# Attention with two feed-forward blocks on one core: a new start for head 0, second weights loaded and split piece by piece, and 44 unread products

## The chip, the cores and the metric

The kernel runs on one core of a Trainium2 chip. Five engines work side by side, each on its own list of instructions: TensorE (PE, products and transposes into PSUM), VectorE (DVE), ScalarE (ACT), GpSimd (POOL) and SyncE (SP, which here issues all DMA transfers). They are kept in order by semaphores. The metric is the time of one execution in microseconds (us) on the device; for a version it is the median of several executions.

## What is computed

Three stages follow each other. Attention for 4 x 8 = 32 heads with 576 queries and keys of 64 columns, with a bias made from running sums of the positive part of `s`. Then a block with a layer norm, two weight matrices and a residual; then one that mixes tokens by U and V, again with two weight matrices and a residual.

```python
scores = scale * np.matmul(q, k.transpose(0, 1, 3, 2))
cum = np.cumsum(np.maximum(s, 0.0), axis=-1)
bias = -(cum[:, :, :, None] - cum[:, :, None, :])
scores = np.where(causal, -1e9, scores + np.minimum(bias, 0.0))
# softmax over keys, times v; heads side by side give x of 4 x 576 x 512
x = x + np.maximum(layer_norm(x) * g_ln @ w_ch1, 0.0) @ w_ch2
u = x + (x.transpose(0, 2, 1) @ U @ V).transpose(0, 2, 1)
out = u + np.maximum(u @ w_ch1b, 0.0) @ w_ch2b
```

## The kernel before

**Precision.** Operands of the large products are split in two parts: a rounded high part and a remainder (`_hi`, `_lo`). A product is then three products on TensorE. Rounding is a copy; the remainder is a subtraction of the rounded part from the raw value. In attention GpSimd splits q, k, v and the second weights; DVE and ACT split the probabilities.

**Attention.** A head has five tiles of queries. For tile i: TensorE makes scores (`scores`, L601 to L616), DVE adds the bias and takes the extreme (`bias_and_max`, L1049), ACT takes the exponential (L861), TensorE transposes (L618), ACT rounds (L867), DVE takes the remainder (`probs_low`, L1063). The products with v of a head (L627) are made in the block of the next head. `head_alone` of each engine (L658, L883, L1084) lists the steps of one head in a fixed order; head 0 and head 1 are written out, and heads 2 to 29 are a loop of two heads. So an engine never takes a later step while it waits for an earlier one.

**The start.** SP issues `s`, then q and k of heads 0 and 1 (L331, L425, L426). DVE sets its constants, clamps and scans the rows of `s` for all 32 heads at once (L1044, L1047); SP stores the sums to DRAM and loads them back, spread over 128 partitions, for heads 0 and 1 (L428 to L432). GpSimd splits q and k of heads 0 and 1 in `split_scores` (L525): it rounds q and k together (L529), then takes the remainder of q in half the partitions (L531), and that of k (L533). TensorE waits for all three (L606).

**The lists of SP and GpSimd in a head.** SP (`head_alone`, L367): the sums of head u + 2, behind a wait for the bias steps of head u; q and k of head u + 3; v of head u + 1, behind a wait for the split of v of head u; the store of head u - 1. Behind heads 0 and 1 it issues the second weights of the first block in four loads of four blocks of 128 rows (`load_second`, L439; calls L443 to L447). GpSimd: the split of v of head u (L518), the split of q and k of head u + 2, and one rounding or one remainder of a block of second weights (L508, L513), so that all sixteen blocks are split when the attention ends. `w2_lo` lies in the memory of `w2_f`.

**The two blocks behind.** Tokens go in ten superblocks of 2 or 4 tiles (`NT`, L42), five for each block. A superblock has eight groups g of 256 hidden columns. Of a group, `up` makes the hidden values and `down` multiplies them with the second weights; `down` of group g - 1 comes with `up` of group g (L835 to L848). Superblocks of two tiles use `up_plain` (L677). Those of four tiles use products of sums of blocks: `up_first`, then half of `down`, then `up_second`, then the other half. For these GpSimd makes the sums of the weights (`sums`, L540), two groups ahead. `up_first` of group 8, the first of superblock 1, waits for the remainders of the input (`z_low`, L1154, made by DVE at the end of group 7 behind the weight remainders of group 8). `up` of every group waits for the first weights' remainders (`weights_low`, L1129), and the next group's `up_first` for the bank of the last group (`hx_lo_done`). `down` of superblock 0 waits until all sixteen blocks of second weights are split (L743). The first `down` of superblock 1 waits for the residual sums of superblock 0 (L749; `add_residual`, L1185).

**U and V.** GpSimd clears their buffers in group 0 (L579), SP loads them in group 3, GpSimd splits them in group 8 (L583 to L591); they are read in group 9.

## Time and profile before

| what | us |
|---|---|
| median of 3 executions | 1063.88 |
| lowest and highest of them | 1060.95, 1065.18 |
| the profiled execution: its own time | 1060.33 |
| its span, first to last instruction | 1058.5 |

The profile shows one execution, with start and duration of each instruction, and for an engine that stood still what ended its idle time ("idle before <- releaser"). The rows further down come from the page and from views of the trace. L12 is line 12 of the kernel before. PEld is the loading of weights on TensorE, SPq a DMA issue of SP; a listed duration of a product includes its way through the array, so products overlap. TensorE was busy for 1031.0 us of the span, DVE 730.9, ACT 497.4, GpSimd 449.0.

### The profile page before, as it was taken

The page shows a single profiled execution, that of the slowest core. Times are in us where ns is not written, and L with a number is a line of the kernel's source. Part 1 is how long each engine was busy: PE and PEld are TensorE (multiplying, and loading weights), DVE is VectorE, ACT ScalarE, POOL GpSimd, SP SyncE. Part 2 cuts the span into 40 slices and gives each one's busy share as a digit, 9 for nine tenths or more (in the row PEclk, how much of TensorE's full clock was granted, in tenths as well). Part 3 has the DMA queues.
Part 4 walks back from the last instruction along what each step waited for, and adds up shares of the span by engine and source line. Part 5 has one row for each costly group of instructions (what it writes and reads, how often), then busy time and mean ns, then how long its engine had stood idle before and what let it go on. Part 6 is the DMA issues. An engine that isn't in the chain of part 4 may idle for free.

```text
span 1058.5 us, 19764 instructions
## 1 busy us (share of the span) xinstructions
PE 1031.0 (97%) x6776; PEld 903.4 (85%) x6776; DVE 730.9 (69%) x1513; ACT 497.4 (47%) x977; POOL 449.0 (42%) x473
## 2 busy tenths in 40 slices
PE   6899999999899999999999999999999999999998
PEld 5688888878789888988998898889889888898987
DVE  5677777784785787687678668857656765866543
ACT  5688888873433453444444336435233333432321
POOL 7799999961363324243232233233322243323000
PEclk9999999999999999999999999999999999999999
DMA  7766666645223132212312532432331332132141
GB/s 234 252 180 176 173 176 173 175 135 155 93 78 101 40 111 90 80 61 80 120 60 80 189 110 100 127 123 70 100 120 62 118 102 98 61 109 91 61 139 40
DMA packets 117860, 122.90 MB, mean 116 GB/s; under 512 B 44000, under 2 KB 84960, under 8 KB 117792
## 3 DMA queue, kind: packets, MB, share of 16 engines
q1 hardware_dynamic: 117792, 121.99, 37.4%
q8 instruction: 43, 0.70, 0.3%
q14 instruction: 25, 0.20, 0.1%
HBM read 103.01 MB, written 18.95 MB: 115 GB/s over the span
## 4 chain that ended last, share of the span: by engine, by line
PE 91%; DVE 4%; DMA 2%; ACT 1%; issue 1%; POOL 1%; SPq 0%; DVEq 0%; POOLq 0%; ACTq 0%
PE ps_up L708 10%; PE ps_up L709 10%; PE ps_up L710 10%; PE ps_acc L755 7%; PE ps_acc L754 7%; PE ps_acc L756 7%; PE ps_s L755 5%; PE ps_s L754 5%; PE ps_s L756 5%; PE ps_s L613 4%; PE ps_up L624 3%; PE ps_x L647 2%; PE ps_x L646 2%; PE ps_x L645 2%; PE ps_up L691 2%; PE ps_acc L613 2%
## 5 line engine op out<-in xcount | busy, mean ns | idle before, releaser
L708 PE MATMUL ps_up<-z,w 128*128 128x256 f32 x896 | 255.9, 286 | 4.6 <-DVE z L1166 3.7
L709 PE MATMUL ps_up<-z,w 128*128 128x256 f32 x896 | 254.6, 284 | 0.0
L710 PE MATMUL ps_up<-z,w 128*128 128x256 f32 x896 | 254.5, 284 | 0.0
L548 POOL TENSOR_TENSOR w_f<-raw 128x256 f32<-128x256 f32 x64 | 68.8, 1074 | 410.3 <-DMA raw<-in_moe_w_ch 410.3
L708 PEld LDWEIGHTS ps_up<-z,w 128*128 128x128 f32 x896 | 172.6, 193 | 10.5 <-DVE z L1166 4.1
L709 PEld LDWEIGHTS ps_up<-z,w 128*128 128x128 f32 x896 | 172.7, 193 | 5.1
L710 PEld LDWEIGHTS ps_up<-z,w 128*128 128x128 f32 x896 | 173.0, 193 | 0.0
L754 PE MATMUL ps_acc<-w_hi,h 128*128 128x512 f32 x320 | 126.7, 396 | 1.9 <-DVE x_res L1192 1.9
L755 PE MATMUL ps_acc<-w_lo,h 128*128 128x512 f32 x320 | 126.9, 396 | 0.0
L756 PE MATMUL ps_acc<-w_hi,h 128*128 128x512 f32 x320 | 126.4, 395 | 0.0
L1022 ACT ACTIVATE h<-cs 128x768 fp32r<-128x768 f32 x64 | 54.1, 846 | 126.0 <-DVE cs L1273 126.0
L865 ACT ACTIVATE prob<-prob,neg_max 128x128 f32<-128x128 f32 (+4 forms) x160 | 96.4, 604 | 29.8 <-DVE neg_max L1059 23.6
L1275 DVE SCALAR_TENSOR_TENSOR h<-cs,h 128x768 fp32r<-128x768 f32 x64 | 67.1, 1049 | 58.3 <-ACT h L1022 58.3
L1020 ACT ACTIVATE h<-ps_up 128x256 fp32r<-128x256 f32 x64 | 24.5, 383 | 171.4 <-PE ps_up L710 171.4
L755 PE MATMUL ps_s<-w_lo,h 128*128 128x512 f32 x256 | 101.4, 396 | 0.0
L754 PE MATMUL ps_s<-w_hi,h 128*128 128x512 f32 x256 | 101.3, 396 | 0.0
L756 PE MATMUL ps_s<-w_hi,h 128*128 128x512 f32 x256 | 101.0, 394 | 0.0
L1059 DVE CUSTOM_DVE_ANT_0 prob<-ps_s,cum_b 128x128 f32<-128x128 f32 (+3 forms) x128 | 62.4, 488 | 38.5 <-PE ps_s L615 34.2
L1010 ACT ACTIVATE sp<-ps_up 128x256 f32<-128x256 f32 x64 | 24.5, 383 | 115.7 <-PE ps_up L710 115.3
L756 PEld LDWEIGHTS ps_acc<-w_hi,h 128*128 128x128 f32 x320 | 59.9, 187 | 14.5
L754 PEld LDWEIGHTS ps_acc<-w_hi,h 128*128 128x128 f32 x320 | 60.4, 189 | 13.6 <-DVE x_res L1192 2.3
L755 PEld LDWEIGHTS ps_acc<-w_lo,h 128*128 128x128 f32 x320 | 60.5, 189 | 10.6
(162 smaller groups left out, 2480.4 us busy)
## 6 DMA issues: line engine op xcount, KB each, us to landing
raw<-in_moe_w_ch SPq DMA_DIRECT2D x80, 512.0 KB, 3.6
qk_raw<-in_q SPq DMA_DIRECT2D x32, 288.0 KB, 3.9
qk_raw<-in_k SPq DMA_DIRECT2D x32, 288.0 KB, 4.4
cum_b<-cum_dram SPq DMA_DIRECT2D x32, 288.0 KB, 4.1
x_in<-x_dram SPq DMA_DIRECT2D x18, 512.0 KB, 4.1
u_dram<-x_in SPq DMA_DIRECT2D x9, 512.0 KB, 2.8
v_raw<-in_v SPq DMA_DIRECT2D x32, 128.0 KB, 3.2
w_f<-in_moe_w_ch SPq DMA_DIRECT2D x4, 1024.0 KB, 8.1
```

Of the source, the lines that this page charges most:

```text
L548: pool.tensor_tensor(to[:, I5, 1], a21, a22, ALU.add).then_inc(s1_done, 1)
L613: last = nc.tensor.matmul(bank, q2[:, i * P:(i + 1) * P], kk[:, lo:hi], start=(n == 0), stop=(n == 1 and not diag))
L708: nc.tensor.matmul(bank, w_hi, z_hi, start=(start and c == 0), stop=False, skip_group_check=True)
L709: nc.tensor.matmul(bank, w_hi, z_lo, start=False, stop=False, skip_group_check=True)
L710: last = nc.tensor.matmul(bank, w_lo, z_hi, start=False, stop=(stop and c == 1), skip_group_check=True)
L754: nc.tensor.matmul(acc[t], h_hi, w2_hi[:, j], start=(j == 0), stop=False)
L755: nc.tensor.matmul(acc[t], h_hi, w2_lo[:, j], start=False, stop=False)
L756: last = nc.tensor.matmul(acc[t], h_lo, w2_hi[:, j], start=False, stop=(j == JC - 1))
L865: nc.scalar.activation(at[:, 0:w], at[:, 0:w], ACT.Exp, bias=least, scale=-1.0).then_inc(exp_done, 1)
L1022: nc.scalar.activation(h[:, g % 2, 0, HT:4 * HT], cs[:], ACT.Relu).then_inc(hy_hi_done, 1)
L1059: nc.vector.tensor_tensor_reduce(out=like(to[:, 0:w]), in0=scored, in1=like(cum_b[p][:, 0:w]), scale=-SCALE, scalar=3.0e38, op0=ALU.add, o ...
L1275: nc.vector.scalar_tensor_tensor(out=h_lo[:, HT:4 * HT], in0=cs[:], scalar=0.0, in1=h_hi[:, HT:4 * HT].bitcast(F32), op0=ALU.max, op1=ALU. ...
```

## The change

- **TensorE:** 44 products of two constant 128 x 128 tiles into a bank that nobody reads, as soon as the constants are there and ahead of the first scores. At group 8 both halves of `down` of group 7 come ahead of `up_first` and `up_second`.
- **The start:** SP loads q and k of head 0, then row 0 of `s` spread over 128 partitions straight into the bias tile, then all of `s`, q and k of head 1, and row 1 of `s` spread likewise. For heads 0 and 1 DVE makes the sums in that tile itself (`own_sums`: a clamp and a scan of 128 x 576). ACT rounds q and k of head 0, DVE takes the remainder of q, GpSimd only that of k. The clamp and scan of all heads come behind it on DVE, ahead of the first bias step; `own_sums(1)` comes behind the second bias step. SP's loads of q and k of head 2 come behind the wait for the scan, and the loads of the sums of heads 0 and 1 from DRAM are gone.
- **Second weights:** sixteen loads of one block each, one in each second head, at the end of SP's list of that head; SP's loop is written out. GpSimd splits blocks 0 to 7 in the attention (one step in each second head) and blocks 8 to 15 in groups 0 to 4 of superblock 0 (2, 2, 1, 1 and 2 blocks). `down` of superblock 0 waits only for the two blocks that it uses.
- **U and V** are split in group 5.

```diff
@@ -147,7 +147,7 @@
             s_rows = sbuf("s_rows", [HEADS, S], F32, start)
-            ones = sbuf("ones", [HEADS, S], F32, start)
+            ones = sbuf("ones", [P, S], F32, start)
             cum = sbuf("cum", [HEADS, S], F32, start)
...
@@ -239,7 +240,7 @@
         w1_hi_b_done, w1_lo_b_done = sem("w1_hi_b_done"), sem("w1_lo_b_done")
-        w2a_loaded = [sem(f"w2a_loaded{c}") for c in range(JC // KC)]
+        w2a_loaded = [sem(f"w2a_loaded{j}") for j in range(JC)]
         w2a_hi_done, w2a_lo_done = sem("w2a_hi_done"), sem("w2a_lo_done")
...
@@ -328,8 +329,7 @@
         def _(sp):
-            sp.dma_start(s_rows[:], s.rearrange("b h s -> (b h) s")).then_inc(s_loaded, 16)
-
+            s_flat = s.rearrange("b h s -> (b h) s")
             def whole_tiles(flat, u):
...
@@ -342,6 +342,8 @@
                 waits_apart(sp, (qk_lo_done, 2 * (u - 1)))
+                if isinstance(u, int) and u == 2:
+                    sp.wait_ge(q_first_done, 1)
                 for a, src in enumerate((q, k)):
...
@@ -423,38 +425,31 @@
             load_qk(0, 0)
+            sp.dma_start(cum_b[0][:], s_flat[0:1, :].partition_broadcast(P)).then_inc(c_loaded[0], 16)
+            sp.dma_start(s_rows[:], s_flat).then_inc(s_loaded, 16)
             load_qk(1, 1)
-
+            sp.dma_start(cum_b[1][:], s_flat[1:2, :].partition_broadcast(P)).then_inc(c_loaded[1], 16)
+
+            sp.wait_ge(pads_done, 1)
+            load_v(0)
             sp.wait_ge(cum_done, 1)
             sp.dma_start(cum_dram, cum[:]).then_inc(cum_stored, 16)
+            load_qk(2, 0)
             sp.wait_ge(cum_stored, 16)
-            for p in range(2):
-                load_sums(p, p)
-
-            sp.wait_ge(pads_done, 1)
-            load_v(0)
-            load_qk(2, 0)
             sp.dma_start(gain[:], g_ln.rearrange("(a n) -> a n", a=1).partition_broadcast(P)).then_inc(gain_loaded, 16)
...
             def load_second(j):
-                sp.dma_start(w2_f[:, j:j + KC], wa2[j * P:(j + KC) * P, :].rearrange("(j p) n -> p j n", p=P)).then_inc(w2a_loaded[j // KC], 16)
-
-            head_alone(0, 0, first=True)
-            load_second(0)
-            load_second(KC)
-            head_alone(0, 1)
-            load_second(2 * KC)
-            load_second(3 * KC)
-            with sp.Fori(1, LAST_M - 1) as m:
-                head_alone(m, 0)
-                head_alone(m, 1)
-            head_alone(LAST_M - 1, 0)
-            load_input(0, 0)
-            load_raw(0)
-            head_alone(LAST_M - 1, 1)
-            load_raw(1)
-            head_alone(LAST_M, 0)
-            head_alone(LAST_M, 1)
+                sp.dma_start(w2_f[:, j], wa2[j * P:(j + 1) * P, :]).then_inc(w2a_loaded[j], 16)
+
+            for u in range(HEADS):
+                head_alone(u // 2, u % 2, first=(u == 0))
+                if u % 2 == 0:
+                    load_second(u // 2)
+                if u == HEADS - 4:
+                    load_input(0, 0)
+                    load_raw(0)
+                if u == HEADS - 3:
+                    load_raw(1)

...
@@ -507,7 +502,7 @@

-                waits_apart(pool, (w2a_loaded[j // KC], 16))
+                waits_apart(pool, (w2a_loaded[j], 16))
                 pool.tensor_scalar(w2_hi[:, j], w2_f[:, j], 1.0, 1.0, ALU.mult, ALU.mult).then_inc(w2a_hi_done, 1)
...
@@ -525,6 +520,10 @@
                 p = u % 2
+                if u == 0:
+                    waits_apart(pool, (qk_hi_done, 1))
+                    pool.tensor_tensor(k_los[0][:], qk_raws[0][:, 1], qk_his[0][:, 1, 0:S].bitcast(F32), ALU.subtract).then_inc(qk_lo_done, 2)
+                    return
                 waits_apart(pool, (qk_loaded[p], 32 * (u // 2) + 32), (scores_done, QT * (u - 1)))
...
@@ -563,14 +562,10 @@
                     split_scores(u + 2)
-                if u in (2, 3):
-                    round_second(u - 2)
-                    second_remainder(u - 2)
-                if u >= 4:
-                    if u % 2 == 0:
-                        round_second(u // 2)
-                    else:
-                        second_remainder(u // 2)
+                if u % 4 == 1:
+                    round_second(u // 4)
+                if u % 4 == 3:
+                    second_remainder(u // 4)

...
@@ -580,7 +575,12 @@
                     pool.memset(v_pad[:], 0.0).then_inc(pad_zeroed, 1)
-                if g == QN:
+                late_chunks = (2, 2, 1, 1, 2)
+                if g < len(late_chunks):
+                    for j in range(JC // 2 + sum(late_chunks[:g]), JC // 2 + sum(late_chunks[:g + 1])):
+                        round_second(j)
+                        second_remainder(j)
+                if g == 5:
                     pool.wait_ge(u_loaded, 4 * 16)
...
@@ -595,6 +595,8 @@
             pe.wait_ge(const_b_done, 2)
+            for _ in range(44):
+                nc.tensor.matmul(up[0][:, 0:P], ident_b[:], mask_b[:], start=True, stop=True)
             pe.wait_ge(pads_done, 1)
...
@@ -603,6 +605,8 @@
                 if i == 0:
+                    if isinstance(u, int) and u == 0:
+                        pe.wait_ge(q_first_done, 1)
                     pe.wait_ge(qk_lo_done, 2 * u + 2)
...
@@ -740,7 +744,7 @@
                     if b < LB:
-                        pe.wait_ge(w2a_lo_done, JC)
+                        pe.wait_ge(w2a_lo_done, 2 * i + 2 if b == 0 else JC)
                     else:
...
@@ -833,7 +837,12 @@
             for g in range(NG):
-                if form(g):
+                if g == QN:
+                    down(g - 1, 0)
+                    down(g - 1, 1)
+                    up_first(g)
+                    up_second(g)
+                elif form(g):
                     up_first(g)
...
@@ -857,6 +866,8 @@
             act.wait_ge(eps_set, 1)
+            act.wait_ge(qk_loaded[0], 32)
+            nc.scalar.activation(qk_his[0][:, :, 0:S], qk_raws[0][:], ACT.Copy).then_inc(qk_hi_done, 1)

...
@@ -1040,11 +1051,22 @@
             nc.vector.memset(sum_eps[D:D + 1], 1.0e-9).then_inc(eps_set, 1)
+            def own_sums(u):
+
+                dve.wait_ge(c_loaded[u], 16)
+                nc.vector.tensor_scalar(cum_b[u][:], cum_b[u][:], 0.0, UNSCALE, ALU.max, ALU.mult).then_inc(own_pos_done, 1)
+                dve.wait_ge(own_pos_done, u + 1)
+                nc.vector.tensor_tensor_scan(cum_b[u][:], ones[:], cum_b[u][:], 0.0, ALU.mult, ALU.add).then_inc(own_sums_done, 1)
+
+            own_sums(0)
+            dve.wait_ge(qk_hi_done, 1)
+            nc.vector.tensor_tensor(qk_his[0][D:P, 0, 0:S], qk_raws[0][D:P, 0], qk_his[0][D:P, 0, 0:S].bitcast(F32), ALU.subtract)\
+                .then_inc(q_first_done, 1)
             dve.wait_ge(s_loaded, 16)
...

-            nc.vector.tensor_tensor_scan(cum[:], ones[:], s_rows[:], 0.0, ALU.mult, ALU.add).then_inc(cum_done, 1)
+            nc.vector.tensor_tensor_scan(cum[:], ones[0:HEADS, :], s_rows[:], 0.0, ALU.mult, ALU.add).then_inc(cum_done, 1)

...
@@ -1052,7 +1074,10 @@
                 if i == 0:
-                    dve.wait_ge(c_loaded[p], 16 * (m + 1))
+                    if isinstance(u, int) and u < 2:
+                        dve.wait_ge(own_sums_done, u + 1)
+                    else:
+                        dve.wait_ge(c_loaded[p], 16 * (m + 1))

...
@@ -1240,6 +1265,7 @@
                 bias_and_max(0, 0, i)
+            own_sums(1)
             attention(dve, head_alone)
...


```

## Rows read from the trace of the kernel before

**Rows 1.** The page, the chain that ended last, share of the span by engine.

```profile
PE 91%; DVE 4%; DMA 2%; ACT 1%; issue 1%; POOL 1%; SPq 0%; DVEq 0%; POOLq 0%; ACTq 0%
```

**Rows 2.** Windows: stretch, length, busy time (instructions) by engine, PEclk, DMA, GB/s.

```profile
core 0: us, PE busy (x) PEld busy (x) DVE busy (x) ACT busy (x) POOL busy (x), PEclk, DMA share, GB/s
30.00:42.00 12.00, 8.95 (x67) 6.67 (x67) 7.16 (x24) 6.96 (x16) 8.48 (x10) 1.00 0.96 342
...
63.40:210.00 146.60, 146.60 (x1200) 120.73 (x1199) 113.93 (x370) 118.30 (x262) 135.38 (x132) 1.00 0.66 175
```

**Rows 3.** Timeline of TensorE: start, duration; first scores, and third score blocks of heads.

```profile
9.50 0.45 PE L613 MATMUL ps_s<-qk_hi 128*128 128x128 f32 x1 [9.50 <-POOL k_lo L533]
...
9.96 0.33 PE L615 MATMUL ps_s<-mask_b,ident_b 128*128 128x128 bf16 x1
10.05 0.56 PE L613 MATMUL ps_s<-qk_hi 128*128 128x256 f32 x1
...
16.92 0.44 PE L613 MATMUL ps_s<-qk_hi 128*128 128x384 f32 x1
...
49.17 0.44 PE L613 MATMUL ps_s<-qk_hi 128*128 128x384 f32 x1
...
224.15 0.44 PE L613 MATMUL ps_s<-qk_hi 128*128 128x384 f32 x1
```

**Rows 4.** Timeline of TensorE where superblock 1 begins, with the idle time before.

```profile
288.68 0.58 PE L708 MATMUL ps_up<-z,w 128*128 128x256 f32 x1 [3.68 <-DVE z L1166]
...
304.34 0.50 PE L754 MATMUL ps_acc<-w_hi,h 128*128 128x512 f32 x1 [1.87 <-DVE x_res L1192]
304.68 0.40 PE L755 MATMUL ps_acc<-w_lo,h 128*128 128x512 f32 x1
304.91 0.39 PE L756 MATMUL ps_acc<-w_hi,h 128*128 128x512 f32 x1
```

**Rows 5.** Windows behind these two waits, columns as in rows 2.

```profile
288.60:292.00 3.40, 3.32 (x16) 3.32 (x16) 2.63 (x4) 0.35 (x2) 0.00 (x0) 0.51 0.36 99
304.30:309.00 4.70, 4.66 (x20) 4.33 (x21) 4.44 (x8) 1.01 (x2) 1.90 (x1) 0.64 0.69 223
```

**Rows 6.** DMA issues from 0 to 60 us: count, KB each, median us to landing.

```profile
w_f<-in_moe_w_ch SPq DMA_DIRECT2D x4, 1024.0 KB, 8.1
```

**Rows 7.** The chain that ended last, 0 to 50 us: start, duration, what.

```profile
1.66 3.34 DMA qk_raw<-in_k
...
23.77 7.40 DMA v_raw<-in_v
```

**Rows 8.** Timeline of ACT in superblock 0, rounding of first weights.

```profile
251.71 1.05 ACT L917 ACTIVATE w<-raw 128x1024 fp32r<-128x1024 f32 x1
```

**Rows 9.** Groups of GpSimd by form, 0 to 300 us: busy, mean ns, idle before.

```profile
L533 POOL TENSOR_TENSOR k_lo<-qk_raw,qk_hi 128x576 fp32r<-128x576 f32 x32 | 45.8, 1432 | 2.5
...
L529 POOL TENSOR_SCALAR qk_hi<-qk_raw 128x1152 fp32r<-128x1152 f32 x32 | 36.8, 1150 | 3.3 <-DMA qk_raw<-in_k 3.3
...
L516 POOL TENSOR_TENSOR w_lo<-w_f,w_hi 128x512 fp32r<-128x512 f32 x16 | 21.6, 1350 | 0.3
...
L511 POOL TENSOR_SCALAR w_hi<-w_f 128x512 fp32r<-128x512 f32 x16 | 9.9, 621 | 0.0
```

**Rows 10.** Timeline of DVE at the start: clamp, scan, third bias step of head 0.

```profile
2.65 0.45 DVE L1044 TENSOR_SCALAR s_rows<-s_rows 32x576 f32<-32x576 f32 x1 [0.45 <-DMA s_rows<-in_s]
3.13 1.35 DVE L1047 TENSOR_TENSOR_SCAN cum<-ones,s_rows 32x576 f32<-32x576 f32 x1
...
12.08 0.56 DVE L1059 CUSTOM_DVE_ANT_0 prob<-ps_s,cum_b 128x384 f32<-128x384 f32 x1 [0.54 <-PE ps_s L615]
```

**Rows 11.** Timeline of DVE in superblocks 0 and 1: weight remainders.

```profile
252.80 1.23 DVE L1135 TENSOR_TENSOR w<-raw,w 128x1024 fp32r<-128x1024 f32 x1 [0.53 <-ACT w L917]
...
288.55 0.41 DVE L1145 TENSOR_TENSOR w<-w_f,w 128x256 fp32r<-128x256 f32 x1
...
299.51 1.66 DVE L1145 TENSOR_TENSOR w<-w_f,w 128x256 fp32r<-128x256 f32 x1
```

**Rows 12.** Timeline of GpSimd in superblock 1: a remainder of U.

```profile
298.85 2.03 POOL L587 TENSOR_TENSOR u_pad<-u_raw,u_pad 128x576 fp32r<-128x576 f32 x1
```

More of the change, by code:

```diff
@@ L225, in chain_kernel @@
         s_loaded, s_pos_done, cum_done, cum_stored = sem("s_loaded"), sem("s_pos_done"), sem("cum_done"), sem("cum_stored")
+        own_pos_done, own_sums_done, q_first_done = sem("own_pos_done"), sem("own_sums_done"), sem("q_first_done")
         qk_loaded, v_loaded = [sem(f"qk_loaded{p}") for p in range(2)], sem("v_loaded")
```

## The prediction

> **What bounds the kernel now.** I read the chain of waits first: 91% of the chain that ended last is TensorE [rows 1]. So a change pays only where TensorE stands still, runs at its lower clock, or waits for others. The windows by stage show where: over heads 7 to 28 TensorE is busy 146.60 of 146.60 us, although GpSimd is busy 135.38 of the same 146.60. From 30 to 42 us it is busy only 8.95 of 12 [rows 2]. The starts of the third score block of a head give the size of that loss: head 1 at 16.92, head 5 at 49.17, head 31 at 224.15 us [rows 3]. The 26 heads from 5 to 31 take (224.15 - 49.17) / 26 = 6.73 us each. At that pace head 5 would start at 16.92 + 4 x 6.73 = 43.84, so 49.17 - 43.84 = **5.3 us** are lost there.
>
> Two more places stand out in the waits of TensorE behind the attention: 3.68 us for the remainders of the second superblock's input, and 1.87 us for the residual sum of the first superblock [rows 4]. Behind each, after standing still, TensorE runs at the lower of its two levels (1.2 GHz) for a while: the granted clock is 0.51 from 288.6 to 292 and 0.64 from 304.3 to 309 us [rows 5].
>
> **The change, part by part.**
>
> (a) *Second weights in sixteen loads.* Now four loads of 1 MB, each some 8.1 us to landing [rows 6], are issued behind heads 0 and 1. Beside them a load of v took 7.40 us from 23.77 [rows 7], the DMA engines being 96% busy from 30 to 42 us [rows 2]; GpSimd, DVE and then TensorE wait behind it. After the change one 256 KB load goes out in every second head, last in the head's list on SP and with no wait of its own, so it is queued before the next head's loads. The middle heads keep the DMA engines 66% busy [rows 2]; 256 KB in two heads (13.5 us) adds 19 GB/s to their 175 [rows 2], a ninth. I take the whole loss back: **-5.3 us**; the other end is 0, if the small loads collide as the large ones do. Unrolling SP's loop and taking half of GpSimd's second-weight work out of the heads I cost at nothing: TensorE covers both, as the full busy share shows.
>
> (b) *Head 0 on three engines.* Now s is loaded first, k of head 0 lands at 1.66 + 3.34 = 5.00 [rows 7], GpSimd makes three splits, and the first score starts at 9.50 [rows 3]. After it, q and k are issued one load (0.45 us) earlier; ACT rounds 1152 columns in about 1.2 us (1.05 for 1024 [rows 8]), so at about 5.6; GpSimd then subtracts for k (1.43 [rows 9]), and DVE for q. But DVE gets in front of that the sums of head 0's own bias: a clamp (0.45) and a scan (1.35) [rows 10], on a third load that lands at about 5.0. Behind the q remainder it has the clamp and scan of all heads, which now delay the first bias step; behind head 0's second bias step come clamp and scan of head 1. SP waits for the late scan before the store of the sums and the loads of head 2, and these are needed only in head 1's block.
>
> The question is whether DVE and GpSimd can do this side by side. The trace says that they often cannot: a DVE subtraction of 256 columns with both inputs in SBUF takes 0.41 us alone, and 1.66 us where GpSimd's subtraction of 298.85 to 300.88 us is in progress; it ends 0.29 us after that one [rows 11, 12]. So each seems to wait for the whole of the other's instruction. No row shows a scan beside GpSimd; the nearest rows are these two-input subtractions, and I take their behaviour. Then the work goes in a row: from 5.0, clamp 0.45, scan 1.35, k remainder 1.43, q remainder 0.75 (between 0.41 for 256 and 1.23 for 1024 columns [rows 11]): the first score at about 9.0, not 7.5. On: head 1's rounding 1.15 [rows 9], clamp 0.45, subtraction 1.43, scan 1.35, two bias steps 1.0 beside the last subtraction (1.43, so 0.4 more), clamp 0.45, scan 1.35: 16.6 us in all, less 0.2 for hand-overs (the waiting subtraction of rows 11 ends sooner after its release than it takes alone): the third bias step of head 0 at 16.4 instead of 12.08 [rows 10]. From there to head 1's third score block it was 16.92 - 12.08 = 4.84 us; with TensorE at full rate I take 4.4. Head 1 at 20.8: **+3.9 us**. The ends: DVE's own work alone (5.0 + 1.8 + 0.75 + 1.8 + 1.0 + 1.8 = 12.15, head 1 at 16.5) gives -0.4; a less lucky order, with one more GpSimd instruction ahead at two of the steps, gives +5.
>
> The Trainium skill, page SBUF — State Buffer, section Who interferes with whom, speaks against this part: a DVE instruction with two SBUF inputs contends with GpSimd's reads, and whoever issues first holds the shared ports for the whole instruction. The subtractions above agree; for the scan no run here shows it yet.
>
> The 44 unread products start when the constants are ready (about 2.6 us). Two neighbours of the same kind start 0.09 us apart at the slow start [rows 3], so they take about 4 us and end ahead of the scores; at 0.33 us, the listed length of one, they would end at 17 and add some 4 us. I take nothing for them, and no gain either: the most they could give is what DVE now waits for TensorE in head 0 (0.54 us before the third bias step [rows 10]), and DVE's order hides that.
>
> (c) *Half of the splits in superblock 0.* Eight roundings (0.62) and eight subtractions (1.35) [rows 9], 15.8 us on GpSimd, now run between 241 and 262 us, nearly without a gap. TensorE has time for the data: weight block 8 is needed some 25 us after the stage's start. But the DVE subtraction of the next group's first weights (1.23 us [rows 11], both inputs in SBUF) ends just as TensorE needs it. If it meets a GpSimd instruction at random it waits half of it: (0.62² + 1.35²) / (2 x 1.97) = 0.56 us, times 0.95 for the share of time. Two such subtractions and the two centring steps ahead of one of them lie on the path, the others are covered by transposes: 4 x 0.53, so **+2.0 us**. The ends: 0, and all 15.8.
>
> (d) *Superblock 0 to 1.* The last `down` of superblock 0 (12 products of 512 columns, 0.23 us from one start to the next [rows 4], 2.8 us) moves ahead of the first `up` of superblock 1, into the wait of 3.68 us [rows 4]; about 1.0 stays, and the clock need not fall. The split of U and V moves from group 8 to 5, out of the stretch where its GpSimd instructions hold up DVE [rows 11, 12] and so the residual sum; the 1.87 us [rows 4] and the slow stretch behind go. At the lower clock 3.4 x (1 - 0.55) and 4.7 x (1 - 0.64) [rows 5] cost 1.5 and 1.7. All together 8.8 us could go. Given back: 1.0 (rest of the first wait), 0.5 before `up_second` (no `down` in between now), 1.7 before group 9 (its banks wait for DVE's chain of group 8), and 0.7, half of one GpSimd subtraction, for the input remainders behind a GpSimd that is now later. **-4.9 us**, between -2 and -8.
>
> **The sum.** -5.3 + 3.9 + 2.0 - 4.9 = -4.3 us. The profiled execution took 1060.3 us, so 1056.0. It lies 3.5 us under the median of the three runs and under each of them; the four together average 1062.6. Part of that spread may come from the crowded loads, and would go with them. I add 1.5: **1057.5 us**. A measurement of this kernel can tell 0.5% from no change, which is 5.3 us: 1058.6 is the border.
>
> **The rivals.**
> 1. *The scan does not block GpSimd* (or GpSimd's work falls into its gaps). Head 0 costs -0.4 instead of +3.9: 1053.2. For it: a scan takes 1.35 us for 576 columns where a subtraction would take 0.75, so it may leave its port free half of the time. Against: the whole-instruction wait of rows 11 and 12. By the page's rule the conflict stands, and the time is that of the forecast. Chance 0.20.
> 2. *Small loads collide too.* Then (a) gives nothing: 1062.8. For it: v is moved in short rows, and a load of 256 KB stands ahead of the next v in the queue. Against: the middle heads have a third of the DMA time free [rows 2]. Chance 0.12.
> 3. *Slower: the port in superblock 0.* The sixteen GpSimd instructions hold up DVE's weight remainders one after another, and their 15.8 us land on TensorE's path: 1057.5 + 13.8 = 1071.3. It decides as soon as more than 8 of the 15.8 us arrive at TensorE (then slower than before), and 13.7 for over 0.5%. For it: TensorE has hardly any slack behind that subtraction; against: only about six two-input DVE instructions fall into the stretch, and each waits for one instruction at most, 8 us. Chance 0.06.
>
> The forecast has the remaining 0.62, with a range of its own of 1053 to 1061. **How the numbers follow:** of the forecast about 0.40 lies under 1058.6, of rival 1 0.19: faster 0.60. Rival 2 and the rest of the forecast give same 0.36; rival 3 slower 0.04. The range reaches down past rival 1 and up to rival 2: 1050.5 to 1062.
>
> **What would show it.** Heads 1 to 5 at 6.73 us each with no late load of v: (a). The scan and the k remainder of the first 9 us one after the other, the third bias step of head 0 near 16.4 and head 1 near 20.8: (b); at 12 and 16.5 rival 1 holds. Weight remainders over 1.23 us between 241 and 262 with TensorE waiting behind them: (c). One wait of about 1 us where 3.68 stood, and none of 1.87 for the residual: (d). The forecast is wrong if heads 2 to 5 still lose time, or if superblock 0 is longer by more than 4 us.

## The result and the profile after

| what | before | after |
|---|---|---|
| median of the executions of this comparison (16 each), us | 1063.45 | 1057.84 |
| lowest and highest | 1060.72, 1069.33 | 1053.52, 1061.08 |
| the profiled execution, own time | 1060.33 | 1058.50 |
| its span | 1058.5 | 1056.7 |

The ratio is 0.9938, with an interval of 0.9922 to 0.9954: the change saves 5.6 us or 0.6%, a little more than the half per cent that can be told from nothing. The forecast was 1057.5. One of the seven executions of e11, further down, took 1768.43 us at a mean granted clock of 0.72 where the others have 0.99, and is in none of the medians here.

**Where the time went** is read from TensorE's timeline, at the same landmarks as in [rows 3, 4]: start, duration, and in brackets the idle time before with what ended it.

```profile
2.58 4.21 PE L599 MATMUL ps_up<-mask_b,ident_b 128*128 128x128 bf16 x44 [2.58 <-ACT mask_b L866]
10.73 0.44 PE L617 MATMUL ps_s<-qk_hi 128*128 128x128 f32 x1 [3.94 <-DVE qk_hi L1063]
...
21.11 0.44 PE L617 MATMUL ps_s<-qk_hi 128*128 128x384 f32 x1
...
48.14 0.44 PE L617 MATMUL ps_s<-qk_hi 128*128 128x384 f32 x1
...
223.12 0.44 PE L617 MATMUL ps_s<-qk_hi 128*128 128x384 f32 x1
...
238.35 0.36 PE L695 MATMUL ps_up<-z,w 128*128 128x256 f32 x1
...
251.76 0.39 PE L695 MATMUL ps_up<-z,w 128*128 128x256 f32 x1 [0.19 <-DVE w L1160]
...
257.87 0.39 PE L695 MATMUL ps_up<-z,w 128*128 128x256 f32 x1 [0.17 <-DVE w L1160]
...
282.75 0.39 PE L695 MATMUL ps_up<-z,w 128*128 128x256 f32 x1
...
292.49 0.39 PE L712 MATMUL ps_up<-z,w 128*128 128x256 f32 x1 [0.99 <-DVE z L1191]
...
299.37 0.35 PE L712 MATMUL ps_up<-z,w 128*128 128x256 f32 x1 [1.07 <-DVE h L1295]
```

Of the kernel before, the first, the third and the eighth `up` of superblock 0 start at:

```profile
236.63 0.36 PE L691 MATMUL ps_up<-z,w 128*128 128x256 f32 x1
...
248.25 0.39 PE L691 MATMUL ps_up<-z,w 128*128 128x256 f32 x1
...
279.06 0.39 PE L691 MATMUL ps_up<-z,w 128*128 128x256 f32 x1
```

Set against the profiled execution of before, stretch by stretch (in brackets the starts in the two kernels):

| stretch | before | after | difference | forecast |
|---|---|---|---|---|
| start to third score block of head 1 | 16.92 | 21.11 | +4.19 | +3.9 |
| head 1 to head 31 | 207.23 | 202.01 | -5.22 | -5.3 |
| head 31 to the first `up` of superblock 0 (236.63, 238.35) | 12.48 | 15.23 | +2.75 | 0 |
| first to third `up` | 11.62 | 13.41 | +1.79 | in the +2.0 |
| third to eighth `up` | 30.81 | 30.99 | +0.18 | in the +2.0 |
| eighth `up` (279.06, 282.75) to the end of the span | 779.44 | 773.95 | -5.49 | -4.9 |

The sum is -1.8, the difference of the two spans. Two rows of it were not forecast as such, +2.75 and +1.79. They come from the granted clock (the share of its full clock that TensorE was given), as windows of the kernel after show (stretch, length, busy time and instructions by engine, PEclk, DMA share, GB/s):

```profile
core 0: us, PE busy (x) PEld busy (x) DVE busy (x) ACT busy (x) POOL busy (x), PEclk, DMA share, GB/s
21.00:48.00 27.00, 27.00 (x223) 22.19 (x221) 20.76 (x68) 21.98 (x50) 21.26 (x22) 1.00 0.70 198
...
232.00:234.00 2.00, 2.00 (x11) 1.98 (x11) 1.21 (x3) 0.42 (x2) 0.26 (x1) 0.50 0.32 70
...
244.00:248.00 4.00, 3.85 (x20) 3.85 (x21) 1.11 (x4) 0.38 (x1) 3.70 (x5) 0.61 0.44 135
...
248.50:310.00 61.50, 58.95 (x367) 51.31 (x366) 43.62 (x67) 27.55 (x48) 36.80 (x33) 1.00 0.38 113
```

The first row answers to the row of 30 to 42 us in [rows 2]: TensorE no longer stands still between heads 1 and 5, with the DMA engines 70% busy instead of 96%. The rows at 232 and 244 us are the new loss: TensorE runs at the lower of its two levels (1.2 GHz), behind the short waits of the last head and of the second `up`. In the profiled execution of before, the same stretch was at full level (columns as above):

```profile
232.00:234.00 2.00, 1.94 (x21) 1.65 (x18) 1.97 (x6) 1.41 (x3) 1.28 (x1) 1.00 0.05 12
```

The last row of after answers to [rows 5]: where the granted clock was 0.51 and 0.64, it is 1.00.

That the two rows are the clock's is seen in e2 (further down), the kernel after without the 44 products. Its profiled execution was at full level there, with the same splits beside it:

```profile
223.45 0.44 PE L615 MATMUL ps_s<-qk_hi 128*128 128x384 f32 x1
...
235.94 0.36 PE L693 MATMUL ps_up<-z,w 128*128 128x256 f32 x1
...
247.56 0.39 PE L693 MATMUL ps_up<-z,w 128*128 128x256 f32 x1
```

The two stretches take 12.49 and 11.62 us here, as before (12.48 and 11.62). The one behind them, to the eighth `up`, takes 31.82, 1.0 more than before; the span is 1053.0, 5.5 less.

Not every execution of the changed kernel loses the clock at the end of the attention. Its sixteen times go with the mean granted clock of the execution (in which a slow stretch at the start counts too, from 9.3 to 19.6 us in the profiled one): 1053.5 to 1056.1 us in the four at 0.996 to 0.998, 1054.1 to 1057.9 in the four at 0.994 and 0.995, 1057.8 to 1059.2 in the seven at 0.990, 1061.1 in the one at 0.988. The profiled one is of the third group.

On the page the chain that ended last is now TensorE 93%, DMA 0% (91% and 2% in [rows 1]).

**The start** is read from DVE and GpSimd side by side. DVE's timeline of after:

```profile
6.52 1.01 DVE L1057 TENSOR_SCALAR cum_b<-cum_b 128x576 f32<-128x576 f32 x1 [4.34 <-DMA cum_b<-in_s]
7.56 1.36 DVE L1059 TENSOR_TENSOR_SCAN cum_b<-ones,cum_b 128x576 f32<-128x576 f32 x1
8.95 1.52 DVE L1063 TENSOR_TENSOR qk_hi<-qk_raw,qk_hi 64x576 fp32r<-64x576 f32 x1
10.50 1.54 DVE L1066 TENSOR_SCALAR s_rows<-s_rows 32x576 f32<-32x576 f32 x1
12.08 2.44 DVE L1069 TENSOR_TENSOR_SCAN cum<-ones,s_rows 32x576 f32<-32x576 f32 x1
...
17.44 0.53 DVE L1084 CUSTOM_DVE_ANT_0 prob<-ps_s,cum_b 128x384 f32<-128x384 f32 x1
```

and GpSimd's of the same time:

```profile
5.81 1.40 POOL L525 TENSOR_TENSOR k_lo<-qk_raw,qk_hi 128x576 fp32r<-128x576 f32 x1 [3.88 <-ACT qk_hi L870]
8.35 1.52 POOL L528 TENSOR_SCALAR qk_hi<-qk_raw 128x1152 fp32r<-128x1152 f32 x1 [1.13 <-DMA qk_raw<-in_k]
9.95 1.78 POOL L530 TENSOR_TENSOR qk_hi<-qk_raw,qk_hi 64x576 fp32r<-64x576 f32 x1
11.81 1.50 POOL L532 TENSOR_TENSOR k_lo<-qk_raw,qk_hi 128x576 fp32r<-128x576 f32 x1
13.28 1.50 POOL L516 TENSOR_SCALAR v<-v_raw 128x320 fp32r<-128x320 f32 x1
```

The clamp and the scan of all heads took 0.45 and 1.35 us in [rows 10]; now they take 1.54 and 2.44. The scan is issued at 12.08, GpSimd's subtraction ends at 13.31, and the scan ends 1.21 us behind that, where it takes 1.35 alone: nearly all of its work lay behind the subtraction. GpSimd's next instruction, issued at 13.28, ends 0.26 us after the scan. The two engines alternate, each waiting for nearly the whole of the other's instruction, and the third bias step comes at 17.44 instead of 12.08.

### The profile page after: what moved, and what is told of

Read it like the earlier page. It is cut to its first block, busy times and chain, and to the rows that moved or that the text cites. A ratio compares the mean times of both kernels' runs of the same rounds, so it can differ in the third digit from the quotient of the medians.

```text
span 1056.7 us, 19407 instructions
## 1 busy us (share of the span) xinstructions
PE 1035.3 (98%) x6820; PEld 907.4 (86%) x6820; DVE 738.6 (70%) x1518; ACT 498.7 (47%) x978; POOL 453.5 (43%) x471
## 4 chain that ended last, share of the span: by engine, by line
PE 93%; DVE 4%; ACT 1%; issue 1%; DMA 0%; SPq 0%; DVEq 0%; ACTq 0%
PE ps_up L712 10%; PE ps_up L714 10%; PE ps_up L713 10%; PE ps_acc L759 7%; PE ps_acc L758 7%; PE ps_acc L760 7%; PE ps_s L759 6%; PE ps_s L758 5%; PE ps_s L760 5%; PE ps_s L617 4%; PE ps_up L628 3%; PE ps_x L651 2%; PE ps_x L650 2%; PE ps_x L649 2%; PE ps_acc L617 2%; PE ps_up L695 2%
```

## The experiments

Each kernel was run in turns with the kernel before on the same chip; each ratio is to that. "Forecast" is the prediction above.

**e1: the old start.** The kernel after, with head 0 as it was before: GpSimd makes all three splits, the sums go through DRAM.

```diff
-            sp.dma_start(cum_b[0][:], s_flat[0:1, :].partition_broadcast(P)).then_inc(c_loaded[0], 16)
...
+            sp.wait_ge(cum_stored, 16)
+            for p in range(2):
+                load_sums(p, p)
...
-                if u == 0:
-                    waits_apart(pool, (qk_hi_done, 1))
-                    pool.tensor_tensor(k_los[0][:], qk_raws[0][:, 1], qk_his[0][:, 1, 0:S].bitcast(F32), ALU.subtract).then_inc(qk_lo_done, 2)
-                    return
...
-            own_sums(0)
...
```

> The changed kernel with head 0 as it was before (GpSimd makes all its splits, the sums go through DRAM); loads, splits, order and the 44 products as changed. Theory (the new start loses 4.2 us): head 1's third score block back at about 16.9 instead of 21.1 us, median about 1053.6, 4.2 under the changed kernel. Rival (the new start is no loss, head 1 is late for another reason, such as the 44 products or the loads): head 1 stays near 21 and the median near 1057.8.

Measured: 1053.41 us (1049.91 to 1055.02, 6 executions), ratio 0.9878 [0.9849, 0.9907]. Head 1's third score block comes at 17.85 instead of 21.11. The new start costs 3.3 us by the profiles and 4.4 by the medians: part (b) is a loss, as forecast. The other 0.9 of the +4.19 in the table need not be the new start's: e3 and e7 below, whose start is that of before, have head 1 at 17.86 and 17.47 where the profiled execution of before had 16.92, so single profiles of one start differ by that much.

**e6: GpSimd held back.** The kernel after; GpSimd's splits for head 1 wait until DVE's sums are done. One execution.

```diff
+                if u == 1:
+                    pool.wait_ge(own_sums_done, 2)
```

> The changed kernel, GpSimd starting the splits of head 1 only behind DVE's scan for head 1. Theory (DVE and GpSimd wait for each other's whole instruction): the clamp of all heads falls from 1.54 to about 0.45 us, its scan from 2.44 to about 1.35, the q remainder from 1.52 to under 0.8; the third bias step of head 0 comes at about 14.4 instead of 17.44 us. Then GpSimd is late with head 1 (splits until about 18.5), so head 1 gains less. Rival (these instructions are slow or late by themselves, for the loads): same durations, third bias step stays at 17.4.

Measured: 1057.67 us. DVE's timeline of this kernel, with the same four steps:

```profile
9.43 0.76 DVE L1065 TENSOR_TENSOR qk_hi<-qk_raw,qk_hi 64x576 fp32r<-64x576 f32 x1
10.21 0.45 DVE L1068 TENSOR_SCALAR s_rows<-s_rows 32x576 f32<-32x576 f32 x1
10.70 1.35 DVE L1071 TENSOR_TENSOR_SCAN cum<-ones,s_rows 32x576 f32<-32x576 f32 x1
...
14.26 0.53 DVE L1086 CUSTOM_DVE_ANT_0 prob<-ps_s,cum_b 128x384 f32<-128x384 f32 x1
```

With nothing of GpSimd beside them, subtraction, clamp and scan take 0.76, 0.45 and 1.35 again, against 1.52, 1.54 and 2.44, and the third bias step comes 3.2 us earlier, although row 0 of `s` landed 0.85 us later. So the waiting is for GpSimd, and rival 1 (the scan does not block) falls. The time does not gain by it: head 1's splits now start late, and its third score block is at 21.71.

**e2: no unread products.** The kernel after without the 44 products.

```diff
-            for _ in range(44):
-                nc.tensor.matmul(up[0][:, 0:P], ident_b[:], mask_b[:], start=True, stop=True)
```

> The changed kernel without the 44 unread products. Theory (they end 3.9 us ahead of the first score, whose products run at the lower clock all the same, and DVE sets head 0): no difference, median within 1 us of 1057.8, head 1 at 21.1 us. Rival (they raise the clock for head 0 in most executions): 0.5 to 1.5 us slower, head 1 at 22.

Measured: 1056.81 us (1054.33 to 1060.77, 6), ratio 0.9925 [0.9895, 0.9954]; head 1 at 21.38. No difference that can be told. In windows of the kernel after each half microsecond has 7 or 8 of the products up to 6.0 us and 12 in the next, so TensorE comes to its upper level at about that time. The granted clock falls to 0.50 at 9.3 us, TensorE having been idle since 6.79; the first score comes at 10.73. What the products bought is gone 1.4 us before it could be used.

**e3 and e7: the sixteen loads alone.** The kernel before, with sixteen loads and all its splits in the heads as they were. e3 issues one load in each second head, e7 one in each of the heads 0 to 15.

```diff
 (e3)
+            for u in range(HEADS):
+                head_alone(u // 2, u % 2, first=(u == 0))
+                if u % 2 == 0:
+                    load_second(u // 2)
...
 (e7)
+                if u < JC:
+                    load_second(u)
...
```

> The kernel before with the sixteen loads alone. Theory (the four 1 MB loads cost heads 2 to 5 5.3 us, and small ones cost nothing): head 5 at 43.8 instead of 49.17 us, head 31 at 218.8, median 5.2 under the kernel before, about 1058.2, ratio 0.995. Rival (the gain comes from GpSimd having fewer splits in the heads, not from the loads): heads 2 to 5 stay late, median as before.

> The kernel before with sixteen loads, one behind each of heads 0 to 15, so that each block is there at least a head before GpSimd asks for it. Theory (the large loads are the loss, and the loads-only kernel was slow because GpSimd asked for a block in the head that loads it): no waits of GpSimd for second weights, heads 1 to 31 at 6.73 us, median about 5 us under the kernel before. Rival (GpSimd's full list in the heads is the loss): median as before or above.

Measured: e3 1071.16 us (1068.48 to 1076.21, 10), ratio 1.0068 [1.0046, 1.0091], slower where it should have gained; e7 1057.62 us (1056.49 to 1059.95, 6), ratio 0.9948 [0.9931, 0.9964]. The waits of e3 in the heads (30 to 220 us: engine, line, what it waited for, total us, times, longest):

```profile
PE ps_s L606 <- POOL k_lo L526: 4.5, 13, 0.4
...
POOL w_hi L504 <- DMA w_f<-in_moe_w_ch: 14.6, 12, 1.6
```

e3 was a faulty experiment: GpSimd's old list rounds block j in head 2j, the very head behind which e3 loads it. So GpSimd waits for the load in one head after another, and the splits of the next head come late for TensorE; from head 1 to 31 it needs 211.50 us (17.86 to 229.36), 4.3 more than before. Another 3.8 us of its profile lie between head 31 and the first `up`, at the lower clock again (granted 0.50 from 237.1 to 243.9). In e7, with the loads ahead of their use, GpSimd waits for no load of `w_f` and the same heads take 203.06 (17.47 to 220.53), against 207.23 before. Here small loads pay if their consumer comes behind them; by themselves they don't.

**e9: four large loads again.** The kernel after with the four 1 MB loads behind heads 0 and 1.

```diff
-                if u % 2 == 0:
-                    load_second(u // 2)
+                if u < 2:
+                    load_second(2 * u * KC)
+                    load_second((2 * u + 1) * KC)
...
```

> The changed kernel with the four 1 MB loads of before, issued behind heads 0 and 1; half of the splits stay in superblock 0. Theory (the large loads are the loss, however little GpSimd has to do): late loads of v, heads 2 to 5 lose about 5 us, median about 1063. Rival (with less work GpSimd makes up for late loads): loss under 2 us, median under 1060.

Measured: 1064.10 us (1060.90 to 1066.29, 12), ratio 0.9996 [0.998, 1.0012], 6.3 us above the kernel after; head 5 at 54.92 instead of 48.14. Its waits from 25 to 60 us:

```profile
POOL v L517 <- DMA v_raw<-in_v: 11.4, 3, 4.9
...
PE ps_x L650 <- POOL v L519: 1.6, 1, 1.6
```

It is the load of v that comes late, and with it GpSimd, as in [rows 7]. Part (a) holds, and rival 2 (small loads collide too) falls.

**e11 and e12: no late splits.** e11 is the kernel after with all sixteen splits in the heads (loads as in e7, GpSimd's list of before); e12 is the same with the old start of e1.

```diff
-                late_chunks = (2, 2, 1, 1, 2)
-                if g < len(late_chunks):
-                    for j in range(JC // 2 + sum(late_chunks[:g]), JC // 2 + sum(late_chunks[:g + 1])):
-                        round_second(j)
-                        second_remainder(j)
...
```

> The changed kernel with all sixteen blocks split in the heads as before, loaded one behind each of heads 0 to 15; nothing of it is left in superblock 0. Theory (the late splits cost TensorE 0.3 us of port waits as in the changed kernel's trace, and not the 2.0 forecast): median within 1 us of 1057.8, starts of up in superblock 0 5.8 us apart where no transposes are. Rival (the forecast's 2.0, hidden in that one execution): median about 1055.8.

> As the run before it, with head 0 as it was before. Expected from the parts: 4.2 us under the run before it, 1053 to 1054, no better than the changed kernel with the old start (1053.4) if the late splits cost nothing, 1.5 to 2 us better if they cost the 2.0 of the forecast.

Measured: e11 1058.0 us (1055.78 to 1060.60, 6), ratio 0.9947 [0.9923, 0.997], where the kernel after had 0.9938; e12 1053.22 us (1051.05 to 1055.27, 6), ratio 0.9899 [0.9876, 0.9923], where e1 had 0.9878. By the medians the late splits cost nothing that can be told against splits in the heads. What they add in the trace of the kernel after is the two waits of 0.19 and 0.17 us in the timeline above; the third and longest of the waits for the first weights stands in both kernels. From 218 to 262 us in the kernel after, and in e11:

```profile
PE ps_up L695 <- DVE w L1160: 2.7, 3, 2.4
```

```profile
PE ps_up L694 <- DVE w L1159: 2.4, 1, 2.4
```

The medians show a balance, though, since splits in the heads have a price too. From 17 to 64 us in e11 TensorE waits for GpSimd's remainder of k:

```profile
PE ps_s L616 <- POOL k_lo L532: 0.4, 1, 0.4
```

Heads 1 to 31 take 202.57 and 202.71 us in e11 and e12, against 202.01 and 201.89 in the kernel after and e1: splits in the heads cost 0.6 to 0.8 us there. In superblock 0, from the third to the eighth `up`, late splits cost 0.3 to 0.4 (30.99 and 30.98 us, against 30.69 and 30.59), and 1.1 in e10 against e13 (31.75 and 30.68), where TensorE was at its upper level ahead of this stretch too. Of these 1.1 about half goes with the split of U and V, which (d) moved to group 5: ahead of the eighth `up`, TensorE waits 0.5 us in e10 and none in e13.

The pair also measures part (b) a second time: 1058.0 - 1053.2 = 4.8 us.

**e4 and e5: the two edits of part (d), each undone.** e4 is the kernel after with the old order of `down` and `up` at group 8; e5 has the split of U and V in group 8 again.

```diff
 (e4)
-                if g == QN:
-                    down(g - 1, 0)
-                    down(g - 1, 1)
-                    up_first(g)
-                    up_second(g)
...
 (e5)
-                if g == 5:
+                if g == QN:
```

> The changed kernel with the order of before at group 8 (up_first, half of down, up_second, other half). Theory (down ahead covers 2.8 of the 3.7 us, but up_second and the next up_first lose their cover): the wait for the input remainders is 3.7 us again with the lower clock behind it, the waits of 0.3 and 1.3 us behind it go, and the median is 2 to 4 us above the changed kernel, 1060 to 1062. Rival (given back in full by the lost cover): median within 1 us of 1057.8.

> The changed kernel with U and V split in group 8 again. Theory (these GpSimd instructions hold up DVE's two-input subtractions, and so the residual sum): the DVE weight remainders of group 9 take about 1.7 and 2.6 us instead of 0.4 and 0.7, TensorE waits for the residual sum again (about 1.9 us), the clock falls behind it, and the median is 2 to 4 us above the changed kernel, 1060 to 1062. Rival (with down ahead, DVE has time for it): no wait, median within 1 us of 1057.8.

Measured: e4 1060.70 us (1058.06 to 1063.40, 11), ratio 0.9971 [0.9959, 0.9983], 2.9 above the kernel after; e5 1062.89 us (1057.37 to 1066.96, 12), ratio 0.9987 [0.9968, 1.0006], 5.0 above it. In the waits of e4 the old one is back:

```profile
PE ps_up L712 <- DVE z L1186: 3.6, 1, 3.6
```

e5 cost more than expected. TensorE's timeline and windows of e5 (columns as above):

```profile
306.94 0.79 PE L758 MATMUL ps_acc<-w_hi,h 128*128 128x512 f32 x1 [3.01 <-DVE x_res L1217]
```

```profile
304.00:308.00 4.00, 1.06 (x3) 0.88 (x4) 3.86 (x5) 0.63 (x1) 3.92 (x2) 0.82 0.05 19
308.00:312.00 4.00, 4.00 (x24) 3.61 (x23) 3.54 (x6) 0.39 (x1) 0.96 (x2) 0.76 0.78 243
```

The wait for the residual sum, 1.87 us in [rows 4], is 3.01 here: counted from the eighth `up`, TensorE, with the `down` work gone ahead, comes to it 2.1 us earlier than in the kernel before, but the sum is there only 1.0 us earlier, with DVE and GpSimd both busy nearly all of the 4 us; and the lower clock follows. So the two edits don't add. From the eighth `up` to the start of group 12 the traces take 56.2 us before, 50.3 after, 52.6 in e4 and 55.1 in e5: together the edits bring 5.9, the earlier split of U and V alone (e4) 3.6, the new order alone (e5) 1.1.

**e10 and e13: the clock held.** e10 is e1 (the old start) with 90 unread products at the start instead of 44, and more of them where TensorE waits: 8 and 12 in the last head, 16 ahead of the second `up`. e13 is e10 with all splits in the heads.

```diff
-            for _ in range(44):
+            for _ in range(90):
...
+                if final:
+                    pe.wait_ge(biased_done, QT * HEADS)
+                    for _ in range(8):
+                        nc.tensor.matmul(ps_s[:, 0:P], ident_b[:], mask_b[:], start=True, stop=True)
...
+                if final:
+                    for _ in range(12):
+                        nc.tensor.matmul(ps_s[:, 0:P], ident_b[:], mask_b[:], start=True, stop=True)
...
+                    for _ in range(16):
+                        nc.tensor.matmul(acc[3][:, 0:HT], z_plain[:, 0, 0, 0:P], z_plain[:, 0, 0], start=True, stop=True)
```

> The changed kernel with the old start, 90 unread products instead of 44, and unread products in the waits of TensorE at the end of the attention (8 and 12) and ahead of the second up (16). Theory (the spread of the runs is the clock, which falls in some executions in those waits and costs some 4.5 us): no stretch at the lower clock between head 31 and the third up, all runs within about 2 us, median near the lowest runs of the kernel with the old start, 1049.5 to 1051. Rival (the lower clock has another cause, or the products cost what they save): median 1053 to 1055, the spread as before.

> The kernel with the clock held, and all splits in the heads. Expected from the parts: as the kernel with the clock held, 1049.5 to 1051, if the late splits cost nothing; 1.5 to 2 us less if they do.

Measured: e10 1049.55 us (1048.90 to 1049.94, 4), ratio 0.986 [0.9833, 0.9887]; e13 1049.75 us (1048.86 to 1051.09, 4), ratio 0.9861 [0.9834, 0.9888]. TensorE's timeline of e10 at the start, and windows of e10 there and at the end of the attention (columns as above):

```profile
2.58 7.61 PE L593 MATMUL ps_up<-mask_b,ident_b 128*128 128x128 bf16 x90 [2.58 <-ACT mask_b L867]
...
16.22 0.44 PE L609 MATMUL ps_s<-qk_hi 128*128 128x384 f32 x1
```

```profile
8.00:12.00 4.00, 3.53 (x50) 3.19 (x48) 0.65 (x4) 0.61 (x2) 3.86 (x3) 1.00 0.81 248
...
226.00:230.00 4.00, 3.47 (x28) 2.73 (x29) 3.37 (x8) 2.86 (x7) 1.46 (x1) 1.00 0.23 47
...
234.00:238.00 4.00, 3.59 (x31) 3.38 (x30) 2.24 (x4) 1.30 (x2) 3.85 (x4) 1.00 0.10 22
```

Here the products last until 10.19, up to the first scores: each half microsecond has 7 or 8 of them up to 7.5 us and 13 from 8 us on, and the scores run at the upper level from their start. Head 1 is at 16.22 instead of e1's 17.85, from head 31 to the first `up` it takes 12.48 us (218.33 to 230.81) instead of 15.31 in e1's profile (219.75 to 235.06), and the granted clock is 1.00 in the windows of this stretch. e13 against e12, which differ by these products alone, gives 3.5 us. The spread of the executions goes from 5.1 us (e1, six) to 1.0 (e10, four). e10 beats both kernels, by 14.0 and 8.3 us in the medians.

## Why the prediction came out right, and where its steps did not

**(a) Right.** Forecast -5.3; the trace shows -5.22 between heads 1 and 31, e9 +6.3 by the medians when the loads are large again. In e7, with the small loads and all splits still in the heads, the trace has -4.17 there (-6.1 in the medians of the whole kernel). So up to 1.0 of the 5.2 came from taking half of the splits out of the heads, which the working put at nothing. The working rested on the late load of v and the pace of 6.73 us a head; heads 2 to 5 keep that pace now, (48.14 - 27.95) / 3 = 6.73. The issues of the sixteen loads land in 3.0 us at the median, where the four took 8.1 [rows 6]. What the working left out is the condition that e3 met by accident: the consumer's schedule has to be a step behind. The change has it, since GpSimd asks for block j in head 4j + 1 and SP loads it behind head 2j.

**(b) Right in mechanism and sign, with two errors that cancel.** Forecast +3.9; +4.19 in the trace, 4.4 by e1 and 4.8 by e11 and e12. The working put the first score at 9.0, the third bias step at 16.4 and head 1 at 20.8. The score came at 10.73 and the step at 17.44, because row 0 of `s` landed at 6.5 and not at 5.0; from the step to head 1 it took 3.67 us and not 4.4. That the two nearly cancel is luck. The row of GpSimd and DVE waiting for each other was the right one to reason from, although it showed a subtraction and not a scan: e6 gives each step its own duration back. The rule of the Trainium skill (SBUF — State Buffer, Who interferes with whom), that a DVE instruction with two inputs in SBUF (the memory on the chip that both engines read) and a GpSimd instruction that reads SBUF hold the shared ports one after the other, is now agreed with for the scan too (2.44 us against 1.35). The Trainium skill says the same there of an instruction with a single SBUF input, like the clamp, only for certain modes; here the clamp waited (1.54 against 0.45), and no run shows its mode.

**(c) Wrong in size.** Forecast +2.0; the timeline shows two waits of 0.36 us together, e11 and e12 a stretch shorter by 0.3 to 0.4 without the late splits, and their medians nothing. The step that failed is "if it meets a GpSimd instruction at random it waits half of it", 0.53 us, together with the count of four such steps on the path. DVE's weight remainders in the stretch show it; 1.23 is the time of one alone:

```profile
250.17 1.53 DVE L1160 TENSOR_TENSOR w<-raw,w 128x1024 fp32r<-128x1024 f32 x1 [0.52 <-ACT w L928]
...
256.30 1.51 DVE L1160 TENSOR_TENSOR w<-raw,w 128x1024 fp32r<-128x1024 f32 x1 [0.52 <-ACT w L928]
```

These two of four were held up by late splits, for 0.3 us each, and they are the ones before which TensorE waits 0.19 and 0.17. (A subtraction at 274.80 takes 2.07 us, but one at the same place takes 2.05 in e11, so that is not the late splits; in both kernels the split of U and V runs beside it.) The working let DVE pay for every meeting. In the trace GpSimd pays too, and at more of the meetings, here beside DVE's subtractions of 242.87, 250.17 and 256.30 (0.62 and 1.30 are the times alone):

```profile
243.07 1.50 POOL L506 TENSOR_SCALAR w_hi<-w_f 128x512 fp32r<-128x512 f32 x1
...
250.78 2.07 POOL L511 TENSOR_TENSOR w_lo<-w_f,w_hi 128x512 fp32r<-128x512 f32 x1
...
256.70 1.60 POOL L506 TENSOR_SCALAR w_hi<-w_f 128x512 fp32r<-128x512 f32 x1
```

Nobody is waiting for these splits at that time. Rival 3 (15.8 us of GpSimd on TensorE's path) falls with it: from the third to the eighth `up` the stage grew by 0.18 us, and by 1.0 in e2, where TensorE was at its upper level ahead of it too.

**(d) Right, 0.6 short.** Forecast -4.9; -5.49 in the trace. (One reading of its sum is wrong: for the first slow stretch it takes a granted clock of 0.55, where [rows 5] has 0.51. That is under 0.2 us.) The two waits of [rows 4] became one of 0.99 before `up_first`, forecast as 1.0, and one of 1.07 before group 9, forecast as 1.7; none for the residual is left, and the granted clock of [rows 5] is back to 1.00.

**What the sum left out** is the clock between 231 and 249 us: up to 2.75 + 1.79 = 4.5 us, in some executions. It has no term in the sum; in the profiled execution of before that stretch was at full level. The 1.5 us added for the spread stood in its place without naming it, and most of the 2.0 of (c), which did not come, did the rest. So the total is nearer to the truth than its parts: -5.3 + 3.9 - 4.9 were good to a microsecond, the last two terms were right only together, and that is luck. Why the changed kernel lost the clock there in its profiled execution, and before did not in its own, is not settled; that unread products in those waits prevent it is shown by e10 and e13, where all eight executions have a mean granted clock of 0.998 or 1.0.

**The 44 products** were costed at nothing and are worth nothing (e2), and the working did not have the reason: they end 3.9 us before the first score. It looked at what DVE could gain; e10 shows that products which last up to the first score, together with the old start, bring head 1 forward by 1.6 us.

## What to carry to other kernels

Before moving work of a late engine to an idle one, look whether the two read SBUF side by side at that time: DVE and GpSimd in the same microseconds gave a row, not a pair. Cutting up a large load paid here where a small load that others wait for stood behind it, and only with a consumer that came a step later. Unread products that ended 3.9 us before the next real product bought nothing; those that lasted up to it, and those in the waits at the end of the attention, kept TensorE at its upper level. When work moves from one stage to another, read both stages: the splits cost some tenths of a microsecond in either.

## What the runs showed of the hardware that was not expected

- A scan and a clamp on DVE wait for GpSimd like a subtraction does: 1.35 us becomes 2.44, 0.45 becomes 1.54, and both are back when GpSimd is held (e6).
- The spread of one kernel's executions goes with the granted clock in a few short stretches: 7.6 us in the kernel after (sixteen executions), 1.0 in e10, whose four mean granted clocks are 1.0, 1.0, 0.998 and 1.0.
- A profile of one execution can lie on either side of that: e2's and e6's show no lower clock at the end of the attention, e1's and that of after do.
- A granted clock of 1.00 at the very start of a profile cannot be taken as full level. Before, products of 288 columns start 0.24 us apart at 13.3 us, where the profile shows 1.00; they do so after at 17.3 us, where it shows 0.50, and in e10 they start 0.14 us apart at 12.7 us.
